# Spreading the first token tile's norm over nine head pairs, with separate semaphores for each head's loads

### Which function is being tuned?

```python
scores = np.matmul(q, k.transpose(0, 1, 3, 2)) / np.sqrt(D)      # 4 x 8 heads, S = 576, D = 64
cum = np.cumsum(np.log(np.clip(f, 0.0001, 1.0)), axis=-1)
scores = np.where(causal, -1000000000.0, scores + cum[:, :, :, None] - cum[:, :, None, :])
attn = np.exp(scores - np.max(scores, axis=-1, keepdims=True))
attn = attn / (np.sum(attn, axis=-1, keepdims=True) + 1e-09)
x = np.matmul(attn, v)                                           # -> x: 2304 tokens x 512
xn = x / np.sqrt(np.mean(x * x, axis=-1, keepdims=True) + 1e-06) * rms_g
g, val = xn @ w_gate, xn @ w_val                                 # 512 -> 1536
y = (g / (1 + np.exp(-g)) * val) @ w_out                         # 1536 -> 512
h = y @ moe2_w_in                                                # 512 -> 2048
out = (h / (1 + np.exp(-h))) @ moe2_w_out                        # 2048 -> 512, float32
```

### What was edited?

Nothing is computed differently; the work is put at other places, and one part is moved to another engine.

- Weights: two a pair in pairs 0 to 5, one in pairs 6 to 13.
- POOL: one chunk of squares in each of iterations 6 to 9, the first sums in iteration 10, both behind `split_qk` and ahead of the weight. `split_qk(0)` goes to DVE.
- PE's `first_mean` and DVE's addition are in iteration 11, ACT's `first_guess` at the head of its iteration 12, DVE's Newton steps at the end of iteration 12 (0, 1), in the middle and at the end of 13 (2, 3), its normalisations in the middle and at the end of 14 (chunks 0, 1) and in the middle of 15 (2, 3), its remainders at the end of 15. ACT's rounded copies are at the head of 15 (chunks 0, 1) and ahead of its copy of entry "t0" (2, 3).
- Loads of the sums: both heads' `cum_b` first, with a semaphore each, then both `cum_t`, with one. `shift` 0 and 1 wait for their own head, `shift` 8 for `cum_t`.
- PE in the drain: the first up-projection before the "t" transposes, the second in between the values; the wait for the whole x moves into `down` with `fi == 0`.

```diff
-W_OF_PAIR = [range(2 * p, 2 * p + 2) if 2 * p < MAIN else range(0) for p in range(NPAIRS)]
-SQUARES_PAIR, MEAN_PAIR = 10, 14
+W_OF_PAIR = [range(2 * p, 2 * p + 2) if p < 6 else range(p + 6, p + 7) if p < 14 else range(0) for p in range(NPAIRS)]
+SQUARES_PAIR, MEAN_PAIR = 6, 11
...
@@ sync: load_cum
                 for hh in range(2):
                     row = cum_dram[2 * p + hh:2 * p + hh + 1, :]
-                    sp.dma_start(cum_b[:, p % 2, hh, :], row.to_broadcast([P, SEQ])).then_inc(cum_in[p % 2], 16)
+                    sp.dma_start(cum_b[:, p % 2, hh, :], row.to_broadcast([P, SEQ])).then_inc(cum_in[p % 2][hh], 16)
+                for hh in range(2):
+                    row = cum_dram[2 * p + hh:2 * p + hh + 1, :]
                     sp.dma_start(cum_t[hh * DH:(hh + 1) * DH, p % 2, :],
-                                 row.to_broadcast([DH, SEQ])).then_inc(cum_in[p % 2], 16)
+                                 row.to_broadcast([DH, SEQ])).then_inc(cum_t_in[p % 2], 16)
@@ gpsimd
-            split_qk(0)
             for p in range(NPAIRS):
                 if p + 1 < NPAIRS:
                     split_qk(p + 1)
+                if SQUARES_PAIR <= p < SQUARES_PAIR + DC:
+                    wait(pool, x_done, HEADS)
+                    square_sums(0, range(p - SQUARES_PAIR, p - SQUARES_PAIR + 1))
+                if p == SQUARES_PAIR + DC:
+                    first_sums()
                 for n in W_OF_PAIR[p][0:1]:
                     split_weight(n // 2, n % 2, w_piece(n, 0), w_piece(n, 1))
                 row_sums(p)
                 for n in W_OF_PAIR[p][1:2]:
                     split_weight(n // 2, n % 2, w_piece(n, 0), w_piece(n, 1))
                 spread_factors(p)
-                if p == SQUARES_PAIR:
-                    pool.wait_ge(x_done, HEADS)
-                    square_sums(0, range(DC // 2))
-                if p == SQUARES_PAIR + 1:
-                    square_sums(0, range(DC // 2, DC))
-                    first_sums()
@@ scalar
+                if p == MEAN_PAIR + 1:
+                    first_guess(0)
+                if p == NPAIRS - 1:
+                    xn_hi(0, 0)
+                    xn_hi(0, 1)
                 if here:
                     take_out(p, 1)
                     exps(p, 3)
                     exps(p, 4)
-                else:
-                    for c in range(DC):
-                        xn_hi(0, c)
...
-                if p == MEAN_PAIR:
-                    first_guess(0)
+                if p == NPAIRS - 1:
+                    xn_hi(0, 2)
+                    xn_hi(0, 3)
                 if here:
                     take_out(p, "t0")
@@ vector: shift
-                if s == 0:
-                    dve.wait_ge(cum_in[p % 2], 64 * (p // 2 + 1))
+                if s < 2:
+                    dve.wait_ge(cum_in[p % 2][s], 16 * (p // 2 + 1))
+                if s == TAIL:
+                    dve.wait_ge(cum_t_in[p % 2], 32 * (p // 2 + 1))
@@ vector
             qk_round(0)
+            dve.wait_ge(qk_hi_done, 1)
+            nc.vector.tensor_tensor(qk_lo[:, 0, :], qk_raw[:, :], f32(qk_hi[:, 0, :]), ALU.subtract).then_inc(qk_split, 1)
...
-                else:
-                    xn_lo(0, 0)
...
-                if p == MEAN_PAIR + 1:
-                    for k in range(4):
-                        newton_step(0, k)
+                if p == MEAN_PAIR + 2:
+                    newton_step(0, 2)
+                if p == NPAIRS - 2:
+                    normalise_x(0, 0)
+                if p == NPAIRS - 1:
+                    normalise_x(0, 2)
+                    normalise_x(0, 3)
                 if here:
                     take_out(p, 0)
...
                     shift(p + 1, 1)
                     shift(p + 1, 2)
                 if p == MEAN_PAIR + 1:
-                    for c in range(DC):
-                        normalise_x(0, c)
+                    newton_step(0, 0)
+                    newton_step(0, 1)
+                if p == MEAN_PAIR + 2:
+                    newton_step(0, 3)
+                if p == NPAIRS - 2:
+                    normalise_x(0, 1)
+                if p == NPAIRS - 1:
+                    xn_lo(0, 0)
@@ tensor: down
                 if fi == 0:
+                    pe.wait_ge(x_done, 2 * NPAIRS)
                     pe.wait_ge(y_done, DC * t + C_Y)
@@ tensor: drain
             both(NPAIRS - 1, 2)
             both(NPAIRS - 1, 3)
+            pe.wait_ge(shifted, TILES * (NPAIRS - 1) + TAIL)
+            up(0, 0, 0)
             transposes(NPAIRS - 1, TAIL, "t0", range(NFULL))
             transposes(NPAIRS - 1, TAIL, "t1", range(NFULL, NT))
-            pe.wait_ge(shifted, TILES * NPAIRS)
-            up(0, 0, 0)
             values(NPAIRS - 1, 0, (0, 1))
+            up(0, 0, 1)
             values(NPAIRS - 1, 1, (0, 1))
             row_factors(NPAIRS - 1)
             values(NPAIRS - 1, 1, (2, 3, 4))
-            up(0, 0, 1)
-            pe.wait_ge(x_done, 2 * NPAIRS)
+            pe.wait_ge(shifted, TILES * NPAIRS)
```

3 lines of the change are left out of this document (2 added, 1 removed).

### What did one profiled run look like?

How to read it: one execution, slowest core, us unless ns; L and a number is a source line. 1 busy time by engine, 2 the same in 40 slices (tenths; PEclk the granted TensorE clock), 3 DMA queues, 4 the chain that set the end, 5 groups by cost and what they waited for, 6 DMA issues and landing times.

```text
span 1072.7 us, 17476 instructions
## 1 busy us (share of the span) xinstructions
PE 1042.1 (97%) x6190; PEld 950.6 (89%) x6190; DVE 353.7 (33%) x835; ACT 358.1 (33%) x819; POOL 251.9 (23%) x259
## 2 busy tenths in 40 slices
PE   5999989899999999999999999999999999999998
PEld 3777766599999999999999999999999999999987
DVE  4777766637124223242232232121211212112111
ACT  4676755623122132131141121322323223232222
POOL 4777754078002002001000578200000000000000
PEclk9999998999999999999999999999999999999999
DMA  6777645122000000000000233000000000000000
GB/s 200 199 218 220 186 133 138 33 69 90 1 0 0 0 0 0 0 0 0 0 0 0 69 102 105 20 1 29 0 10 19 0 29 0 12 17 0 30 1 30
DMA packets 29051, 52.63 MB, mean 49 GB/s; under 512 B 5648, under 2 KB 9744, under 8 KB 29008
## 3 DMA queue, kind: packets, MB, share of 16 engines
q1 hardware_dynamic: 29008, 52.07, 16.7%
HBM read 47.26 MB, written 4.79 MB: 49 GB/s over the span
## 4 chain that ended last, share of the span: by engine, by line
PE 87%; POOL 4%; DMA 4%; DVE 2%; issue 1%; ACT 1%; SPq 0%; POOLq 0%; DVEq 0%; ACTq 0%
PE banks L963 18%; PE banks L965 18%; PE banks L964 18%; PE banks L1048 6%; PE banks L1049 6%; PE banks L1047 6%; PE banks L878 4%; PE banks L910 4%; PE banks L849 4%; DMA w_stage<-w 3%; PE banks L852 1%; POOL w_main L406 1%; PE banks L888 1%; POOL w_kept L406 1%; POOL w_main L411 1%
## 5 line engine op out<-in xcount | busy, mean ns | idle before, releaser
L963 PE MATMUL banks<-xn,w_main 128*128 (+1 forms) x576 | 193.7, 336 | 2.5 <-POOL w_kept L406 1.6
L965 PE MATMUL banks<-xn,w_main 128*128 (+1 forms) x576 | 193.7, 336 | 0.0
L964 PE MATMUL banks<-xn,w_main 128*128 (+1 forms) x576 | 193.3, 336 | 0.0
L774 DVE TENSOR_TENSOR gated_sb<-banks,act_sb 128x384 f32<-128x384 f32 x72 | 40.0, 556 | 228.8 <-PE banks L965 205.9
L963 PEld LDWEIGHTS banks<-xn,w_main 128*128 128x128 f32 x576 | 108.5, 188 | 5.7 <-issue 3.0
L965 PE MATMUL banks<-xn,w_kept 128*128 (+1 forms) x336 | 112.7, 335 | 0.0
L963 PE MATMUL banks<-xn,w_kept 128*128 (+1 forms) x336 | 112.6, 335 | 0.0
L964 PE MATMUL banks<-xn,w_kept 128*128 (+1 forms) x336 | 112.5, 335 | 0.0
L964 PEld LDWEIGHTS banks<-xn,w_main 128*128 128x128 f32 x576 | 108.4, 188 | 2.5
L965 PEld LDWEIGHTS banks<-xn,w_main 128*128 128x128 f32 x576 | 108.4, 188 | 0.0
L561 ACT ACTIVATE hid<-gated_sb 128x384 fp32r<-128x384 f32 x72 | 37.9, 526 | 155.6 <-DVE gated_sb L774 155.6
(11 more groups left out here) (148 smaller groups left out, 2028.5 us busy)
## 6 DMA issues: line engine op xcount, KB each, us to landing
w_stage<-w SPq DMA_DIRECT2D x68, 256.0 KB, 2.6
qk_raw<-qk_t SPq DMA_DIRECT2D x16, 576.0 KB, 3.4
cum_b<-cum_dram SPq DMA_DIRECT2D x32, 288.0 KB, 4.9
v_sb<-v_p SPq DMA_DIRECT2D x16, 320.0 KB, 5.3
cum_t<-cum_dram SPq DMA_DIRECT2D x32, 144.0 KB, 5.5
out<-out_sb SPq DMA_DIRECT2D x18, 256.0 KB, 2.1
qk_raw<-qk_t SPq DMA_DIRECT2D x32, 16.0 KB, 3.4
f_sb<-f SPq DMA_DIRECT2D x1, 72.0 KB, 1.9
```

Source lines behind the costliest of these rows:

```text
L963: nc.tensor.matmul(dst, w_hi_part, m_hi, start=start, stop=False)
L964: nc.tensor.matmul(dst, w_hi_part, m_lo, start=False, stop=False)
L965: return nc.tensor.matmul(dst, w_lo_part, m_hi, start=False, stop=stop)
```

### How long did it take before?

| | us |
|---|---|
| median of 3 executions | 1074.44 (1071.63 to 1078.26) |
| profiled execution | 1074.47 |
| its span in the trace | 1072.7 |
| PE busy | 1042.1 (97%) |
| PE's weight loads busy | 950.6 (89%) |
| DVE, ACT, POOL busy | 353.7, 358.1, 251.9 |

### What was predicted before the run?

PE was taken as the bound, losing time other engines hold up. Gains 9.7 + 0 + 0 − 0.8 + 1.3 + 3.8 = 14.0 us off 1074.47 gave 1060.5 us, range 1056 to 1067.

### Faster or slower?

Run time went down by 1.4%.

The changed kernel takes 1060.1 us (median of 6 runs, 1056.9 to 1062.7) against 1075.0 us of the kernel before, measured beside it (6 runs, 1071.6 to 1078.3): a ratio of 0.986, 95% interval 0.984 to 0.989. That is faster by more than 1%. The forecast was 1060.5. The profiled execution took 1060.7 us, its span 1058.9.

The account below looks back on a forecast made before the run.

Parts of the forecast that it names:

- Squares: Attention, p = 12 and 13: PE's waits behind POOL's squares and remainder vanish; 9.7 us gained (8.5 to 9.8).
- POOL's longer way: Rival: POOL's later L393 sets each of nine pairs; slower, 1087 us at 6.5 late; chance 0.03.
- Mean: PE's four mean matmuls and their wait move to p = 11 and keep their 1.0 us: 0 gained.
- First guess: ACT's guess moved to the head of iteration 12: 1.85 us of waiting, 2.9 taken; 0 gained (−0.9 to +1.0).
- two rows of three fell: First guess: three stretches had long waits, two a fallen clock; so cost taken as 2.9 us, bounds 1.85 and 3.8.
- Newton and normalising on DVE: Attention, p = 13 to 15: PE waits for DVE's copies behind the moved norm work; 0.8 us lost (0 to 2.5).
- Start: Reordered loads and pair 0's remainder on DVE let the first pairs begin earlier; 1.3 us gained (0.5 to 1.6).
- Drain: End of attention: earlier norm and up-projection hiding copies shorten 15.19 us to 11.4; 3.8 gained (2.0 to 4.1).
- Nothing behind attention: What follows attention is bound by PE and moves as a block: 0 us gained or lost.
- (a): Rival: norm work on ACT and DVE makes new waits with fallen clock in p = 12, 13, 15; 1065 to 1066; chance 0.20.
- (d): Rival: the squares' wait is only passed on; 1074 us; chance 0.04.
- (c): Rival: slower, POOL's longer way to L393 sets each of nine pairs; 1087 us at 6.5 late; chance 0.03.

Follow-up runs that it names:

- squares-only run: Kernel before with only the squares, first sums and weights spread as in the change: 1064.3 us, ratio 0.990 to the kernel before.

### Why was the prediction right, point by point?

- **Squares, 9.7 us.** Right, to the tenth, in the change and alone. L396 comes 6.93 us behind the remainder's start where L393 came 6.45 behind it, 0.5 late against 0.4 worked out, and the slack behind it (2.37) was there. The rival that POOL's longer way sets the pairs' pace had nothing: all of them take 11.03.
- **Mean, 0.** Right: 12.05 us in its stretch, before and after.
- **First guess, 0 (−0.9 to +1.0).** The waiting was sized well (1.18 + 0.28 against 1.2 + 0.65), with the engine and the order that were foretold. The step that failed is "I take 2.9, as two rows of three fell": the clock didn't fall. About 0.9 us was gained, the good end of the range. The squares-only run says why that choice had to be a toss: the wait of 2.63 us that the forecast counted as the row without a fall had a fall there. It was the right thing to carry both ends; it would have been better to say that the middle value was none of the outcomes. The waits also cost a little more than their length: L908 starts 1.84 us behind the row factors' start and not 0.49 as in an undisturbed pair, 1.35 late for a wait of 1.18, and over the stretch three waits of 1.90 in sum make it 2.47 longer.
- **Where the guess shows.** I had named p = 12 as the stretch of about 14 us and p = 13 as 11.6. They are 11.03 and 13.49, since the wait at L908 comes just behind the row factors that close the stretch p = 12. Both costs lie in one stretch. That is a slip of the reading, not of the sum.
- **Newton and normalising on DVE, −0.8 (0 to −2.5).** 0.44 us of waiting at the fifth transpose of the group (0.6 forecast), some 0.1 in the next two pairs, which with the overlap lost at the stop makes −0.6. POOL's load on DVE in these pairs stayed hidden.
- **Start, 1.3 (0.5 to 1.6).** 1.7 us, just beyond the good end. The first shift came at 11.12 (11.1 forecast), the third group at 12.58 (13.0) and pair 1's cast at 15.61 (16.2). The remainder took 1.49 us on DVE (1.4 to 1.7 forecast). The landing for the cast is the term that was mis-sized: it came 0.6 us sooner than the estimate. But the 1.7 is the difference of two draws: the second run of the changed kernel had 28.26, and the squares-only kernel, whose start is that of before, had 31.80 and not 30.62. Up to the first 128x288, ahead of the clock's rise, it is 2.0 us (19.25 to 17.21), of which the loads alone bring 1.3. The forecast's "its first scores are there before the loads" held for the first shift only. The second shift waited 0.81 us for PE in the changed kernel (L868, until 12.22), so the earlier scores did count there, and the third group of scores comes at 12.5 to 13.1 us in the eight runs with the remainder on DVE, at 13.3 to 13.6 in the three with it on POOL.
- **Drain, 3.8 (2.0 to 4.1).** 3.6 us (3.8 by the mark of tile 0's first product): 11.56 long against 11.4, with waits of 0.34 and 0.15 against 0.3 and 0.1, and a full clock. The work in it is 11.1 us at a full clock and not 10.8. What the gain is measured from is a draw as well: beside the squares-only kernel's drain of 13.8 it would be 2.2.
- **Nothing behind attention.** Wrong, 1.6 us in this run, 0 to 3.3 in the others with the same norms. The step that failed: "POOL's squares of tile 1 begin with the last x and come some 2 us later relative to PE; their reader is two steps into tile 0, over 10 us on." The reader of the squares was asked for, and it had its time indeed. What was not asked is what else on POOL moves against DVE: POOL's weight splits behind the squares can overlap DVE's norm more, and DVE's eight operations there took 9.2 us instead of 8.1. This was visible beforehand, in the earlier trace rows (1.16 us an operation beside POOL) and in the 1.08 us that PE already waited there; I had used the row for pairs 14 and 15 and not for the place that it comes from. Shown is that the wait is behind the norm (moving the norm takes it away) and what it costs. That POOL lengthens the operations is read from the rows beside each other. That the 2 us shift is what does it is not shown, and three of the seven runs with the early norm speak against it as a rule: their operations took 8.0 us.

In the forecast's chances the rest of (a) with (d) adds up to 0.19 and slower is (c)'s 0.03, where 0.18 and 0.04 stand.

The Trainium skill (GPSIMD Engine Reference, Key points) names contention between POOL and DVE instructions that have two SBUF inputs. In tile 0 the trace agrees: 1.54 and 1.65 us against 0.56 for operations of one shape.

### What carries over to other kernels?

An engine that holds up another may need another order, not less work: the same squares and sums on POOL cost 9.7 us in two lumps behind the factors, 2.9 one by one in that place, and nothing one by one ahead of an operation with 2.4 us of slack. When an engine off the path shifts against the path, go on with it behind its first reader: look where it will next run beside an engine that it slows, and whether that engine already makes someone wait. And carry a wait of PE of some two us as two outcomes, itself alone and itself with the clock's share (1.7 to 2.0 us here), and repair the place rather than the size.

### What did the runs show of the hardware?

- PE's rise from 1.2 to 2.4 GHz at the start came anywhere from before 17.2 to after 23.5 us in kernels with the same start. It moved the row factors of pair 1 between 27.2 and 29.5 us, which is about the 2 us by which single executions scatter.
- The fall of the clock behind a wait goes by something else than the wait's length. A wait of 2.63 us at the same copy went without a fall in three kernels (13.9 us, 1.00) and with one in the squares-only kernel (15.83 us, 0.84), and one of 2.65 with (15.40, 0.89). In tile 0 it was 1.75 us with a fall and 2.28 and 2.37 without; in attention, waits of 0.94 and 1.02 went three times without.
- The granted clock of a stretch reads 1.00 at the start, while products of 128x288 start 0.24 us apart. Only the spacing showed the lower level there.
